# When the first expert's weights are loaded and divided: spread over the attention units, or at their end

**Profiler page.** How to read it: one execution, slowest core, us unless ns; L and a number is a source line. 1 busy time by engine, 2 the same in 40 slices (tenths; PEclk the granted TensorE clock), 3 DMA queues, 4 the chain that set the end, 5 groups by cost and what they waited for, 6 DMA issues and landing times.

```text
span 699.9 us, 13442 instructions
## 1 busy us (share of the span) xinstructions
PE 674.4 (96%) x5277; PEld 608.7 (87%) x5278; DVE 307.5 (44%) x666; ACT 270.5 (39%) x586; POOL 338.1 (48%) x272
## 2 busy tenths in 40 slices
PE   5899999985999999999999999999999999999997
PEld 5788888873999999999999888888888888888887
DVE  7888998988622222221222354332223223323321
ACT  4788998864434444444342122111111112111110
POOL 5234444453678789778699256340530530420002
PEclk9999999997999999999999999999999999999999
DMA  9999986203672983564633142020020000000001
GB/s 194 215 203 195 238 176 173 87 4 116 226 244 101 279 307 124 170 204 114 207 76 105 42 152 76 18 91 12 23 98 0 22 22 6 17 22 1 12 22 58
DMA packets 131061, 77.94 MB, mean 111 GB/s; under 512 B 105992, under 2 KB 121104, under 8 KB 130992
## 3 DMA queue, kind: packets, MB, share of 16 engines
q1 hardware_dynamic: 121840, 61.08, 32.1%
q0 software_dynamic: 4224, 10.65, 4.4%
q10 hardware_dynamic: 4928, 5.29, 2.2%
HBM read 62.56 MB, written 14.44 MB: 110 GB/s over the span
## 4 chain that ended last, share of the span: by engine, by line
PE 91%; DVE 2%; issue 2%; DMA 0%; POOL 0%; ACT 0%; DVEq 0%
PE bank L1659 58%; PE bank L1686 5%; PE bank L1687 5%; PE bank L1688 5%; PE bank L1427 4%; PE bank L1524 3%; PE bank L1465 3%; PE bank L1533 2%; PE bank L1475 2%; PE bank L1512 1%; PE bank L1634 1%; PE bank L1454 1%; DMA xg<-attention_rows,inv_i 0%; DVE lg L1065 0%; DVE Sm L1049 0%
## 5 line engine op out<-in xcount | busy, mean ns | idle before, releaser
L1659 PE MATMUL bank<-yh,ml 128*128 128x512 f32 x324 | 127.5, 394 | 0.0
L1659 PE MATMUL bank<-yh,mh 128*128 128x512 f32 x324 | 126.9, 392 | 0.1
L659 POOL DMA_INDIRECT out<-oo,ids x24 | 23.7, 987 | 196.6 <-DVE oo L1367 196.6
L600 POOL TENSOR_TENSOR wsp<-raw,wsp 128x1536 fp32r<-128x1536 f32 x28 | 97.6, 3517 | 11.7 <-ACT wsp L897 11.7
L1336 DVE SCALAR_TENSOR_TENSOR hTl<-bank,hTh 128x384 fp32r<-128x384 f32 (+4 forms) x64 | 36.9, 579 | 144.4 <-ACT hTh L879 144.2
L1659 PE MATMUL bank<-yl,mh 128*128 128x512 f32 x324 | 91.7, 391 | 0.0
L1659 PE MATMUL bank<-xh,wsp 128*128 128x384 f32 (+6 forms) x402 | 83.4, 343 | 1.0 <-ACT xh L918 1.0
L949 ACT CAST gh<-t 128x512 fp32r<-128x512 f32 x36 | 22.3, 620 | 154.0 <-DVE t L1378 154.0
L1659 PEld LDWEIGHTS bank<-yl,mh 128*128 128x128 f32 x324 | 60.9, 188 | 13.7
L1659 PEld LDWEIGHTS bank<-xh,wsp 128*128 128x128 f32 x402 | 70.4, 188 | 2.1 <-issue 1.2
L1659 PEld LDWEIGHTS bank<-yh,mh 128*128 128x128 f32 x324 | 60.9, 188 | 12.9 <-issue 0.5
(11 more groups left out here) (258 smaller groups left out, 1252.3 us busy)
## 6 DMA issues: line engine op xcount, KB each, us to landing
raw<-in_moe_w SPq DMA_DIRECT2D x14, 1536.0 KB, 6.6
nat<-in_k SPq DMA_DIRECT2D x32, 144.0 KB, 3.1
nat<-in_q SPq DMA_DIRECT2D x32, 144.0 KB, 4.1
vt<-in_v SPq DMA_DIRECT2D x32, 144.0 KB, 2.9
attention_rows<-xc SPq DMA_DIRECT2D x4, 1152.0 KB, 6.6
yT_ff<-expert_columns SPq DMA_DIRECT2D x6, 768.0 KB, 4.6
nat<-in_alpha SPq DMA_DIRECT2D x30, 144.0 KB, 4.0
stg<-in_moe_w SPq DMA_DIRECT2D x3, 1152.0 KB, 18.1
```

Of the source, the lines that this page charges most:

```text
L600: g.tensor_tensor(wsp[:, to, 1, n, part], raw[:, n, part], wsp[:, to, 0, n, part].bitcast(f32), ALU.subtract).then_inc(w_lo[n], 1)
L659: g.indirect_dma_start(out=out, out_offset=bass.IndirectOffsetOnAxis(ap=ids[:, i, 0:1], axis=0), in_=oo[i % 2][:], in_offset=None).then_in ...
L1659: last = mm(o, x, y, start=(n == 0), stop=(n == len(todo) - 1))
```

**Timings so far.**

| what | value |
|---|---|
| time, median of 3 runs | 702.3 us (702.28 to 703.9) |
| the profiled execution | 701.58 us, span 699.9 us |
| TensorE busy | 674.4 us (96%) |
| VectorE, ScalarE, GpSimd busy | 307.5, 270.5, 338.1 us |
| share of PE in the chain that ended last | 91% |
| mean DMA rate | 111 GB/s |

**Computes.**

```python
for t in range(S):                      # attention, state is D x D per head
    state = alpha[:, :, t, :, None] * state + np.einsum('bhd,bhe->bhde', k[:, :, t], v[:, :, t])
    y[:, :, t] = np.einsum('bhd,bhde->bhe', q[:, :, t], state)
...
h = np.maximum(x[mask] @ w1[e], 0.0)    # the expert e of each token
out[mask] = gate_w[mask, None] * (h @ w2[e])
...
h = np.maximum(np.maximum(x @ w1, x @ w2), x @ w3)
return h @ w_out
```

**Modification.** The six loads of the first expert's weights are issued two at a time in the last three rounds of the load loop, behind the last loads of alpha. On GpSimd the twelve divisions, which stood one behind each of the decays of units 4 to 15, now stand in threes behind the decays of units 13, 14 and 15, and the last three behind those.

```diff
             load_one(m + 1, (m + 1) % UPB, 3)
-            if m % 2 == 0 and 2 <= m < 2 + 2 * len(w0_parts):
-                load_w0(m // 2 - 1)
+            if m >= NU - 4:
+                for i in range(2 * (m - (NU - 4)), 2 * (m - (NU - 4)) + 2):
+                    load_w0(i)
...
+        def split_w0(i):
+            if i % 2 == 0:
+                pool.wait_ge(w0_in[(i // 2) % 2], 16 * (i // 4 + 1))
+            part = slice(W0 * i, W0 * (i + 1))
+            split(hi0_f[:, part], lo0_f[:, part], raw0_f[:, part], w0_hi, w0_lo, i + 1)
+
         decay(0, 0)
         decay(1, 1)
         for u in range(NU - 2):
             decay(u + 2, (u + 2) % UPB)
-            if u >= 2:
-                if u % 2 == 0:
-                    pool.wait_ge(w0_in[(u // 2 - 1) % 2], 16 * ((u // 2 - 1) // 2 + 1))
-
+            if u >= NU - 5:
                 pool.wait_ge(dve_w, CR + u + 3)
-                part = slice(W0 * (u - 2), W0 * (u - 1))
-                split(hi0_f[:, part], lo0_f[:, part], raw0_f[:, part], w0_hi, w0_lo, u - 1)
+                for i in range(3 * (u - (NU - 5)), 3 * (u - (NU - 5)) + 3):
+                    split_w0(i)
+        for i in range(9, 12):
+            split_w0(i)
```

**After the run.** Change in run time: +2.1%.

The changed kernel takes 718.0 us (median of 5 runs), the kernel before 702.6 us on the same chip: a ratio of 1.0213, 95% interval 1.0193 to 1.0234, about 15 us slower, where 3.8 us had been forecast (4.0 for late decays, less 0.2 for a hole in TensorE's work). One execution of 849.78 us was disturbed and is left out of the ratio. The profiled execution has a span of 716.0 us, 16.1 us above that of before.

A forecast was written before the change was run, and what follows sets the result against it. TensorE was taken as full from about 26 to 131 us, then VectorE's corrections, waiting for GpSimd's decays, as setting the end: 702.3 + 4.0 (late decays) - 0.2 (hole) = 706.1 us, range 703.9 to 708.3.

The forecast's parts named there:

- late decays: Last units: three divisions (7.1 us) ahead of each decay make VectorE's correction 2.0 us late at unit 14, 4.0 in all.
- a hole in TensorE's work: TensorE near 111 us: one hole of about a microsecond, at best given back by moving the loads; counted as 0.2 us gained.
- The sum: Unit 15's correction: 135.2 + 7.1 for three divisions + 1.8 for a decay = 144.2 us, against 140.21, 4.0 late.
- the lighter queues: Attention stage: little given back, TensorE being full; opposing case: say 4 us shorter, ending at 702.3 (same time: 0.12).
- The index tiles: GpSimd's twelve tiles (9.49 us) behind six divisions end at 168.9 us, before TensorE's sums over them; nothing added.
- the tie that was forecast: Index tiles ending at 168.9 us against TensorE's sums over them ending at 170 with 4.0 us added: about equal.

**Why the prediction was wrong.**

**It forecast 3.8 us and the change costs 15.4.** The direction was right and the main term was missing. The main cause is that VectorE stands still while GpSimd divides without a pause. Six scans (running products of alpha) that took 2.35 us take 6.32, and eight short routing operations that took 2.57 us in sum take 8.02: 9.4 us, all on VectorE's path, which sets the pace in the last units. Each half was shown alone, with the loads in their old places: three divisions put together behind the decay of unit 13 made the kernel 5.3 us slower (4.0 of them in the scans), six put together behind the last correction made it 5.4 us slower though no decay was late. With all divisions moved and the loads where they were, the kernel took 715.1 to 715.3 us, 12 to 13 us above before.

**The step that failed: the three divisions were priced by the decays that they delay, 2.0 us at the correction of unit 14 and 4.0 in all, and VectorE's own operations were left at their old length.** The times on GpSimd were right: three divisions take 7.2 us and the decay follows. But VectorE's arrival was taken as unchanged. It was itself held up in the scans: with the divisions alone moved it came to the correction of unit 14 at 136.48 us, 4.3 us late, when that decay had long been there. Only the correction of unit 15 waited for its decay, for 0.9 to 1.0 us in three of four profiled executions with all divisions moved and not at all in the fourth. Late decays cost 1.0 us at most and not 4.0. (The sum had a slip too: its terms give 144.1 us and 3.9 late, not 144.2 and 4.0, which changes nothing.)

**What was not asked: what VectorE does while GpSimd works.** The trace of before held a hint that was not read. There a division and the decay of the next unit filled 125.26 to 129.45 us, and the scans ran from 128.95 to 131.3; in between VectorE did its operations that read PSUM (k scaled, masks, states), which GpSimd does not slow. One division per unit nearly fits into that stretch, three do not. Even the half microsecond of overlap shows: the six scans took 2.00 us at 41 us, ahead of the first division, and 2.40 at 50 us, behind it. With the loads late and one division behind each of the last decays, the delay stayed at 5.2 us from unit 13 to the routing's last cast: as long as nothing is packed, nothing is lost.

The Trainium skill's page "SBUF — State Buffer", section "Who interferes with whom", states the rule: VectorE shares one read and write port pair with GpSimd; an instruction of VectorE with two SBUF inputs contends with a GpSimd instruction that reads SBUF, and copies, casts and operations of a tensor with a scalar contend when they run in a two-port mode; reductions, and outside those modes instructions with at most one SBUF input, do not. The traces agree: the scans (two SBUF tiles), the product of the candidates with a tile of constants (0.31 to 1.32 us), the comparison `fits` with a constant (0.17 to 1.08) and the cast of `lowf` (0.17 to 1.23) stood, and the reductions (0.19 and 0.30) and the masks that read PSUM (1.88) did not change. `fits` and the cast each ended within 0.04 us of the end of a GpSimd operation. In which mode such operations with one input ran, no run shows.

**TensorE's clock added to it.** While VectorE is late, TensorE waits 3.44 us for the scaled q, and the granted clock then falls to half, its lower level of 1.2 GHz: with three divisions behind unit 13 it was 0.54 and 0.50 in the 7 us that followed, and the products of unit 13 took 2.8 us longer, of which 2.4 showed at the correction of unit 15. That term was not in the sum at all. With all divisions moved it is about 1 us at the correction of unit 15 (6.2 us late against 4.3 at unit 14, of which 1.0 is the wait for the decay) and about 1 us more in the last products, where the changed kernel has a granted clock of 0.75 from 166 to 172 us.

**The loads.** That the lighter queues would give little back was right: from 80 to 100 us TensorE's matmuls fill all 20 us in both kernels, with a DMA share of 0.76 as with 1.01. That the move would cost nothing was not (the sum had it at a gain of 0.2). In the same series on one chip the kernel with late loads took 718.0 us by the median and that with early loads 715.3, though single runs overlap. The late loads come in a stretch with a store of 1,152 KB and the k and q of later units, where transfers ran at 348 to 366 GB/s from 110 to 115 us instead of 194 to 226 in four of the five executions with early loads, and a hole in TensorE's work near 111 us, which was 1.1 to 1.7 us in all but one execution with early loads, was 2.2 to 2.3 us in all three with late ones; behind the longer one the products run slow, at a granted clock of 0.66 to 0.72. The profile names no releaser for the hole, and what TensorE waits for in it stays open.

**The index tiles.** That term was rightly put at nothing, with more room than the tie that was forecast: GpSimd's tiles ended at 175.3 us, TensorE began its sums over them at 180.7. The six divisions ahead of them delayed nothing there.

So the sum, by the runs: 9.4 us of standing VectorE, 1.0 for the late decay, about 2 for TensorE's slow clock behind the waits, 2.7 for the loads: 15.1 of 15.4 us. The 9.4 are the firm part. The 2 are read from single executions and from what remains of the 12 to 13 us of the divisions; the loads are 2.7 by the medians and 2.0 by the means. In the one profiled execution, 16.1 us longer, 4.4 had arisen by the correction of unit 13, before any division at its new place, and only 1.3 are left for the clock behind the waits.

**What to carry to other kernels.**

Work that is spread thinly on an idle engine can be hidden by its rhythm and not by its amount: before packing it, lay it beside the neighbour's timeline and see which of the neighbour's operations would now fall under it, above all those of VectorE with two SBUF tiles beside GpSimd. A wait that another engine is forecast to have is worth pricing only if that engine would be there on time. An engine that is busy for only 48% of the time, as GpSimd was before, may still have no place for a longer series.

**What the runs showed of the hardware that was not expected.**

GpSimd hardly notices the conflict: the first half of a division, which took 1.04 us in the kernel before, took at most 1.19 in the changed kernel beside VectorE's operations, while VectorE's cast went from 0.17 to 1.23 us, about the length of one GpSimd operation. A hole in TensorE's work can differ between executions with the same order of loads: with the loads in their old places it was 1.08 to 1.69 us near 111 us in four executions, and 2.26 in the one with six divisions behind the last correction, whose execution took 712.4 us where its median was 708.6.
